# The transposes ahead of the first expert group: a width read moved, and the fillers placed differently

## The diff under test

Before, each of the first three tiles is followed by one filler, then come the wait for `groups_ready`, the width read and the fourth tile's branch. After, the second tile is followed by two fillers, the wait and the read stand ahead of the third tile, no filler stands between the third and the fourth tile, and three follow the fourth.

```diff
             with pe.If(i < 1):
-                for t in range(TB - 1):
-                    transpose_tile(0, t)
-                    keep_warm(1)
+                transpose_tile(0, 0)
+                keep_warm(1)
+                transpose_tile(0, 1)
+                keep_warm(2)
                 pe.wait_ge(groups_ready, 1)
                 wide = pe.value_load(tile_wide[0:1, 0:1], min_val=0, max_val=1)
+                transpose_tile(0, 2)
                 transpose_fourth(0, wide)
+                keep_warm(3)
```

## What the kernel has to compute

```python
# B, H, S, D = 4, 8, 768, 48; 3072 tokens of 384 values
state = f[:, :, t, :, None] * state + einsum('bhd,bhe->bhde', k[:, :, t], v[:, :, t])   # gated linear attention, 768 steps
x = attn_out.transpose(0, 2, 1, 3).reshape(3072, 384)
...
expert_idx = np.argmax(logits, axis=1)              # 8 experts, one for each token
for e in range(E):
    mask = expert_idx == e
    h = np.maximum(x[mask] @ w1[e], 0.0)            # 384 -> 1024
    out[mask] = gate_w[mask, None] * (h @ w2[e])    # 1024 -> 384
...
a = x @ w_a; b = x @ w_b                            # 384 -> 1536, twice
return (a * b @ w_out).astype(np.float32)           # 1536 -> 384
```

## The kernel as it stood

| what | us |
|---|---|
| median of three runs | 831.35 (830.84 to 831.38) |
| the profiled execution's own time | 830.32 |
| its span | 829.0 |
| TensorE (PE) busy in the span | 807.9 (97%) |
| VectorE (DVE) busy | 363.4 (44%) |
| ScalarE (ACT) busy | 323.1 (39%) |
| mean granted TensorE clock | 0.989 |

### Profiler output for the unedited kernel

How to read it: one execution, slowest core, us unless ns; L and a number is a source line. 1 busy time by engine, 2 the same in 40 slices (tenths; PEclk the granted TensorE clock), 3 DMA queues, 4 the chain that set the end, 5 groups by cost and what they waited for, 6 DMA issues and landing times.

```text
span 829.0 us, 14408 instructions
## 1 busy us (share of the span) xinstructions
PE 807.9 (97%) x5346; PEld 733.3 (88%) x5347; DVE 363.4 (44%) x589; ACT 323.1 (39%) x615; POOL 142.7 (17%) x209
## 2 busy tenths in 40 slices
PE   5999998799999999999999999999999999999998
PEld 4999987799999999997888888888888888888887
DVE  6788887846553645355532322232232223222221
ACT  4777765445544545354421321231222212212211
POOL 4544441424232413000000100010010001001001
PEclk9999999699999999999999999999999999999999
DMA  9777753456562554320000100010010001000001
GB/s 214 193 205 190 200 180 107 90 197 220 193 202 74 204 204 170 98 76 2 1 1 1 38 1 1 1 39 0 1 39 1 1 0 39 1 1 9 29 1 39
DMA packets 32732, 67.59 MB, mean 82 GB/s; under 512 B 12305, under 2 KB 21550, under 8 KB 31534
## 3 DMA queue, kind: packets, MB, share of 16 engines
q1 hardware_dynamic: 28334, 55.93, 22.3%
q0 software_dynamic: 4352, 11.04, 4.3%
HBM read 57.48 MB, written 9.48 MB: 81 GB/s over the span
## 4 chain that ended last, share of the span: by engine, by line
PE 96%; ACT 1%; issue 1%; DMA 1%; DVE 1%; POOL 0%; ACTq 0%; DVEq 0%
PE low_banks L1070 18%; PE scores L1070 18%; PE sums L1077 9%; PE high_banks L1077 9%; PE sums L1012 9%; PE low_banks L1001 7%; PE scores L1001 6%; PE high_banks L1012 4%; PE scores L839 3%; PE sums L855 3%; PE high_banks L828 2%; PE low_banks L814 2%; PE sums L846 2%; PE low_banks L822 1%; PE high_banks L866 1%
## 5 line engine op out<-in xcount | busy, mean ns | idle before, releaser
L592 POOL DMA_INDIRECT out<-out_sb,placed x24 | 23.3, 970 | 470.9 <-ACT out_sb L785 465.1
L1070 PE MATMUL low_banks<-x_hi,wab_hi 128*128 128x512 f32 x216 | 84.1, 389 | 1.5 <-issue 1.5
L1070 PE MATMUL low_banks<-x_hi,wab_lo 128*128 128x512 f32 x216 | 84.7, 392 | 0.0
L1070 PE MATMUL scores<-x_hi,wab_lo 128*128 128x512 f32 x216 | 84.7, 392 | 0.0
L1070 PE MATMUL low_banks<-yT_lo,wab_hi 128*128 128x512 f32 x216 | 84.6, 392 | 0.0
L1070 PE MATMUL scores<-yT_lo,wab_hi 128*128 128x512 f32 x216 | 84.6, 392 | 0.0
L1070 PE MATMUL scores<-x_hi,wab_hi 128*128 128x512 f32 x216 | 84.0, 389 | 0.0
L1466 DVE TENSOR_TENSOR h<-low_banks,a_sb 128x512 f32<-128x512 f32 x36 | 24.9, 692 | 134.3 <-ACT a_sb L768 134.3
L1466 DVE TENSOR_TENSOR h<-scores,a_sb 128x512 f32<-128x512 f32 x36 | 24.9, 692 | 130.4 <-ACT a_sb L768 118.0
L768 ACT ACTIVATE a_sb<-low_banks 128x512 f32<-128x512 f32 x36 | 21.5, 598 | 139.7 <-PE low_banks L1070 139.7
L768 ACT ACTIVATE a_sb<-scores 128x512 f32<-128x512 f32 x36 | 21.5, 598 | 134.7 <-PE scores L1070 134.7
(11 more groups left out here) (233 smaller groups left out, 1862.5 us busy)
## 6 DMA issues: line engine op xcount, KB each, us to landing
w_raw<-in_w SPq DMA_DIRECT2D x8, 1536.0 KB
w_raw<-in_w SPq DMA_DIRECT2D x32, 384.0 KB
tok<-in_tok SPq DMA_DIRECT2D x48, 192.0 KB, 3.3
qk_all<-in_chan SPq DMA_DIRECT2D x48, 192.0 KB, 3.4
xd<-xst SPq DMA_DIRECT2D x24, 192.0 KB, 1.9
wab_raw<-in_wab SPq DMA_DIRECT2D x6, 768.0 KB, 6.9
wout_raw<-in_wout SPq DMA_DIRECT2D x1, 1536.0 KB, 6.6
wout_raw<-in_wout SPq DMA_DIRECT2D x1, 768.0 KB, 4.3
```

The source lines that it names most:

```text
L592: pool.indirect_dma_start(out=out, out_offset=bass.IndirectOffsetOnAxis(ap=placed[:, u * B + t, 0:1].bitcast(i32), axis=0), in_=out_sb[:, ...
L1070: last_op = pe.matmul(bank[2 * i + m][:, :], w[:, KM * m + k, cols], moving, start=(k == 0 and w is wab_hi and x is not None), stop=(k == ...
```

## Expected

TensorE was taken to bound the kernel on both sides of this stretch, through its first expert product or its clock. The sum was 831.35 - 1.5, or 829.9 us, for an earlier clock return; range 829.1 to 831.8.

## Timing with the edit

The edit hardly moved the run time (-0.34%).

The changed kernel takes 827.69 us, the median of seven executions (827.17 to 829.33), against 830.84 us for the kernel before (829.24 to 831.84, seven executions): ratio 0.9966, 95% interval [0.9954, 0.9978]. The profiled execution took 827.59 us with a mean granted clock of 0.994; before, it was 830.32 us and 0.989.

What follows compares the result with a forecast made beforehand.

Steps and rivals of the forecast that it cites:

- the clock was the larger term: Around the first expert product, the granted clock was expected to matter more than the first product's start, worth 0.25 us.
- the earlier return: Clock back at full one stretch earlier, near 156.0 instead of 159.4 us; held for slightly likelier than not.
- the clock would return one stretch earlier, near 156.0 us, for 1.3 to 1.7 us: Behind the first product, 3.4 us at clock 0.50 would cost half as much, a gain of 1.3 to 1.7 us.
- The middle pattern that had been forecast: Clock back near 156.0 us, after the first product's start but before 159.4, giving 829.9 us.
- The sum: Kernel time before minus the clock's gain: 831.35 - 1.5, or 829.9 us.
- the fillers behind the fourth tile's product would be what brings the clock: Fillers fill most of the 1.62 us gap ahead of the first product, so the clock may return near 156.0.
- the first product's start would move little: First expert product expected to start between 153.9 and 154.9 us, against 154.40 before; worth 0.25 us either way.
- the loop's sequencer time might come behind the fillers: 1.62 us of sequencer time wholly behind the fillers: first product at 155.5, clock back a stretch later, about 833.2 us.

## Afterwards

### Why the prediction missed: it named the cause and mis-sized it

**The main cause.** The change makes TensorE's clock return from half (1.2 GHz) to full (2.4 GHz) earlier, in most executions: before the first expert product starts, or sooner after it than it did. In the profiled pair the clock returned at about 159.6 us before and between 151.5 and 152.0 us after, and then stayed at full through the gap ahead of that product. The products of the first group with its first weight matrix (`up` of group 0) took 12.42 instead of 14.83 us: 2.41 of the 2.7 us between the spans. Everything behind them took between 659.3 and 659.8 us in ten profiles of nine kernels, whatever was changed. Eleven of 18 executions of the changed kernel have a mean clock of 0.993 or more, against 2 of 73 of the kernel before, run beside the experiments. Within the changed kernel's eleven executions on a second chip those at 0.993 to 0.994 took 827.26 to 827.68 us, those at 0.991 to 0.992 828.73 to 829.20 us, the one at 0.989 829.73 us.

**That the clock was the larger term** was right. That one kernel's executions differ in it, and that the change moves a share of them, had not been foreseen: the earlier return had been called slightly likelier than not, as if one outcome held for every execution.

**That the clock would return one stretch earlier, near 156.0 us, for 1.3 to 1.7 us** is the step that failed: a term of the sum that was mis-sized. It returned ahead of the first product in the profiled execution, and the 5.2 us that `up` had run at half clock (154.4 to 159.6 us) went, for 2.41 us. The middle pattern that had been forecast exists: in a second profile of the same kernel, on another chip, the clock returned at about 156.7 us, and that execution took 828.87 us. The range had its lower end at 829.1 us, as if the forecast case were the best one; medians of 827.69 us (7 executions) and 828.73 us (11 executions, another chip) lie below it, and a change within 0.2% had been given the better chance, where 0.34% and 0.22% were measured, the second not clear of 0.2% by its interval (0.12 to 0.32%). Two smaller things bear on the number. The sum started from 831.35 us, the median of three executions, and seven have 830.84. And on the second chip the medians lie only 1.42 us apart, inside the 1.3 to 1.7 us that were forecast, because six of its eleven executions had the later returns; that agreement comes from the mix of executions, which the forecast did not have.

**That the fillers behind the fourth tile's product would be what brings the clock** was only part of it. In the profiled execution it was back before they ran. The changed kernel without these three fillers took 830.09 us, ratio 0.9989 to the kernel before; with one filler instead of two ahead of the third tile 829.20 us, 0.9985; with the read back behind the tile 829.85 us, 0.9992. The kernel before with only the second filler added took 830.08 us, 0.9997. The whole gives 0.9966 and 0.9978. So the second filler alone has no effect that can be told from nothing. Of the 0.22 to 0.34% that the whole gives, 0.11% is left without the fillers behind, 0.08% with the read put back and 0.15% without the second filler; these three intervals overlap that of the second run of the whole ([0.9968, 0.9988]), so the order of the parts is not settled. And an early return was worth nothing where the clock fell again ahead of the dense products. The kernel before with nine instead of three fillers ahead of the first tile had the clock back at 150.4 us, lost it shortly before 154 us in the gap, and took 830.64 us, ratio 1.0003. The same nine fillers in the changed kernel gave 827.29 us, with all six executions at 0.994 to 0.996. What in the change holds the clock there, or brings it back soon, is not shown: in the one profile of that kernel it fell at about 152.3 us, in the wait for the third tile, and was back at about 155.7.

The Trainium skill's page "TensorE: Matmul & The Clock Gate", in its part "The HAM clock gate", states that "the default state is throttled, and activity releases the throttle", and that the monitor runs free of the kernel's start. By that rule the same program gets its clock back at different moments; the runs agree in that executions of the changed kernel spread from 0.989 to 0.994 in mean clock, with the return at about 151.7 us in one profile and 156.7 us in another. The monitor itself is in no trace here, so its part in this spread is argued and not shown.

**That the first product's start would move little** missed by one term, the read. The early read (priced at 0.22 us) and the removed filler were expected to bring the small product that stands in for the fourth tile forward by up to 0.77 us, and the first product hardly at all, to between 153.9 and 154.9 us, since the fillers behind and VectorE's copies (`x_lo`) would hold it. The small product did come forward as expected: 0.48 us behind the third tile's first weight load instead of 1.27, part of that from the higher clock. But from the same weight load the first product comes after 2.29 us instead of 2.99. It started at 154.18 us, inside the forecast, and that is luck: 0.48 of the 0.70 us are hidden by a tile that landed later. With the tile at 151.41 us, as before, the start would have been 153.70 by these numbers, an estimate. Where TensorE waited for the tile's transfer, the way was 2.29 to 2.31 us in five profiles with the read ahead of the tile and 2.97 to 2.99 us in three with the read behind it. Where the tile had landed before TensorE came to it, the read's place hardly showed: 2.30 us with the read ahead, 2.41 us behind, one profile each. With the read moved alone, a filler still between the tile and the branch, the way was 2.29 us too and the kernel took 829.80 us, ratio 0.9995 [0.9987, 1.0004]. There the small product stayed where it was (1.26 us behind the tile), and the idle time between it and the first product fell from 1.62 to 0.93 us. So the read's place is what shortens the way, by about 0.7 us and not 0.22, and its own worth in time is small. The copies that had been expected to hold the first product did not do so in the profiled execution: the third tile's `x_lo` was done near 153.5 us (half of the pair of 1.02 us that starts at 153.00), well ahead of 154.18. With the read ahead of the tile and the clock at half there (four profiles), they are done only about 0.3 us ahead of the first product, and whether they or the sequencer come last is open there.

**That the loop's sequencer time might come behind the fillers**, the way in which the time would have ended at 833.2 us, did not happen: with and without the three fillers the way is 2.29 us. That they run while TensorE's sequencer works through the loop's branches and its next read is the likely reason, and is not shown by itself.

**What stays open.** How the gain divides between second filler, read and fillers behind: the intervals of the partial kernels are about 0.1% to each side, as wide as their differences, the whole change did not run on the same chip as most of them, and the three fillers behind were never tried alone. Also what decides in which execution the clock comes back early. With one filler ahead of the third tile, and that tile already there, it came back at about 152.6 us, with TensorE busy without a break since 149.1; in the kernel before with a second filler TensorE was busy without a break from 149.2 to 153.2 us, and the clock came back at about 158.6. Also why an execution of the kernel before seldom (2 of 73) reaches 0.993.

### What to carry to other kernels

When a stretch of waits ends in dense products, read where the granted clock falls and returns, against the first dense product: every us of it at half clock cost about 0.46 us here (2.41 us over 5.2). Fillers in the gap between the last small product and the first dense one cost nothing here, and the change had the better ratio with them (0.9966 and 0.9978 against 0.9989, on different chips); fillers that only raised the clock ahead of a gap gave nothing. Read registers ahead of the wait for the last input: here it took 0.7 us off the way to the first product, though too little of the whole to be measured. Judge such a change by the clocks of many executions, since one profile shows one draw.

### What the runs showed of the hardware that had not been expected

- A fall of the clock soon after its return: back at about 150.4 us and at 0.50 again just before 154 us, with TensorE busy for 1.11 us of the three us from 151 to 154.
- No return of the clock after 4.00 us of unbroken transposes and fillers (149.2 to 153.2 us, kernel before with a second filler), where in the profile of the changed kernel with one filler ahead of the third tile it returned at about 152.6 us, with TensorE busy since 149.1.
- The register read behind the wait for the third tile costs about 0.7 us on the way from that tile to the first product (2.97 against 2.29 us), though it is a single value. Ahead of that wait it is hidden, and it is nearly hidden (2.41 us, one profile) where the tile was there already.
- The gather of the third tile's rows made TensorE wait until 151.41, 151.51, 151.89, 152.25, 152.39, 152.57, 153.12 or 153.23 us in eight of the profiles. That is a spread of 1.8 us, where the change brought the medians 1.42 and 3.15 us down, and no line of the change touches the gather.
